# Rows of unread TensorE products ahead of the first expert tile and of the first dense group

### What does this kernel compute?

```python
state = alpha[:, :, t, :, None] * state + einsum('bhd,bhe->bhde', k_t, v_t)   # stage 1, 768 steps
x = q . state                                                                 # 3072 tokens x 384
e = argmax(x @ w_gate)                                                        # stage 2, one expert a token
x = gate_w * eom * (relu(x @ w1[e]) @ w2[e])
out = ((x @ mw1) * (x @ mw2)) @ mw3 @ mw_out                                  # stage 3
```

### Which lines change?

A helper issues n products of 128x128 by 128x384 from the resident `wo` into bank 6, which nothing reads. 54 stand ahead of the first tile, with waits for seven `wp_high` and seven `wp_low` parts before them; 40 stand ahead of the first dense group, and the two waits for `wp` move up before them.

```diff
+            def idle_products(n):
+
+                for _ in range(n):
+                    t.matmul(bank[6][:, 0:DM], lhsT=wo[:, HI, 0, 0:P], rhs=wo[:, HI, 1, :], start=True, stop=True)
+
             pe.wait_ge(tables, 1)
             pe.wait_ge(w3_high, 2 * FC)
             pe.wait_ge(w3_low, 2 * FC)
+            pe.wait_ge(wp_high, FC - 1)
+            pe.wait_ge(wp_low, FC - 1)
+            idle_products(54)
             pe.sem_inc(tile_done, 1)
             turn_x(0)
             first_product(0, experts_of(0)[0])
...
-            turn_group(0)
             pe.wait_ge(wp_high, FC)
             pe.wait_ge(wp_low, FC)
+            idle_products(40)
+            turn_group(0)
             pe.wait_ge(weights, PIECES)
             group(0, True)
```

### What did one profiled run look like?

The page is one execution under the profiler, slowest core; times in us unless marked ns, Lnnn a source line. Parts: engine busy times, 40 slices in busy tenths (PEclk is TensorE's granted clock), DMA queues, the critical chain, the costliest instruction groups (busy, mean ns, idle before and its releaser), DMA issues.

```text
span 857.4 us, 14184 instructions
## 1 busy us (share of the span) xinstructions
PE 803.6 (94%) x4815; PEld 730.2 (85%) x4816; DVE 349.7 (41%) x563; ACT 226.0 (26%) x428; POOL 268.7 (31%) x198
## 2 busy tenths in 40 slices
PE   3999999989499999999999997699999999999998
PEld 2998899979389999999999997489888898988988
DVE  7998999774022222222222221242332323233131
ACT  1433334323022222222222221121221212223130
POOL 1465566317630626653525630310000101000000
PEclk9999999989699999999999999699999999999999
DMA  6779988537651858876648720210010111000101
GB/s 176 206 225 237 256 239 229 170 121 242 205 199 37 268 164 263 267 230 231 216 160 279 245 72 28 74 37 28 20 37 28 37 37 37 18 18 0 37 0 37
DMA packets 53521, 115.96 MB, mean 135 GB/s; under 512 B 5616, under 2 KB 33008, under 8 KB 53488
## 3 DMA queue, kind: packets, MB, share of 16 engines
q1 hardware_dynamic: 30032, 60.85, 24.8%
q0 software_dynamic: 13664, 39.33, 14.2%
q10 hardware_dynamic: 9792, 15.34, 5.7%
HBM read 63.79 MB, written 21.82 MB: 100 GB/s over the span
## 4 chain that ended last, share of the span: by engine, by line
PE 89%; issue 3%; POOL 3%; DMA 2%; DVE 2%; ACT 1%; SPq 0%; POOLq 0%; ACTq 0%; DVEq 0%
PE bank L467 65%; PE bank L412 5%; PE bank L395 3%; PE bank L414 3%; PE bank L518 3%; PE bank L432 3%; POOL sorted_x L358 2%; PE bank L424 2%; PE bank L400 2%; PE bank L492 1%; DMA xn<-sorted_x 1%; PE bank L441 1%; PE bank L562 1%; DMA qk_t<-in_qk 0%; DMA xd<-sorted_y,slot 0%
## 5 line engine op out<-in xcount | busy, mean ns | idle before, releaser
L467 PE MATMUL bank<-xdt,wt 128*128 128x512 f32 x864 | 200.4, 393 | 1.5 <-DVE xdt L970 1.5
L467 PEld LDWEIGHTS bank<-xdt,wt 128*128 128x128 f32 x864 | 163.2, 190 | 35.4 <-issue 1.9
L467 PE MATMUL bank<-wt,ht_r 128*128 x744 | 138.8, 341 | 2.4 <-DVE ht_r L839 2.4
L467 PE MATMUL bank<-wt,xt_r 128*128 x558 | 136.8, 399 | 2.0 <-DVE xt_r L934 1.4
L467 PEld LDWEIGHTS bank<-wt,ht_r 128*128 128x128 f32 x744 | 129.8, 190 | 2.9 <-issue 2.8
L322 POOL TENSOR_TENSOR wt<-stage,wt 128x1536 fp32r<-128x1536 f32 x32 | 112.0, 3502 | 52.2 <-DMA wt<-stage 51.9
L467 PEld LDWEIGHTS bank<-wt,xt_r 128*128 128x128 f32 x558 | 103.8, 191 | 23.2 <-issue 2.6
L467 PE MATMUL bank<-wp,c_r 128*128 128x384 f32 x576 | 102.7, 339 | 0.0
L467 PEld LDWEIGHTS bank<-wp,c_r 128*128 128x128 f32 x576 | 101.9, 188 | 0.5
L839 DVE TENSOR_TENSOR ht_r<-bank,ht_r 128x512 fp32r<-128x512 f32 x62 | 39.9, 685 | 127.1 <-ACT ht_r L644 127.1
L379 POOL DMA_INDIRECT xd<-sorted_y,slot x24 | 24.4, 1016 | 200.9 <-PE bank L562 112.2
(11 more groups left out here) (113 smaller groups left out, 872.3 us busy)
## 6 DMA issues: line engine op xcount, KB each, us to landing
stage<-in_stream SPq DMA_DIRECT2D x38, 768.0 KB, 5.3
wt<-stage POOLq DMA_DIRECT2D x36, 768.0 KB, 6.2
qk_t<-in_qk SPq DMA_DIRECT2D x48, 192.0 KB, 5.4
sorted_x<-zero_row SPq DMA_DIRECT2D x4, 1536.0 KB, 6.8
xn<-sorted_x ACTq DMA_DIRECT2D x31, 192.0 KB, 2.4
sorted_y<-yn ACTq DMA_DIRECT2D x31, 192.0 KB, 1.9
al_t<-in_alpha SPq DMA_DIRECT2D x48, 96.0 KB, 5.2
v_nat<-in_v SPq DMA_DIRECT2D x24, 192.0 KB, 2.8
```

The costliest lines, as they stand in the source:

```text
L467: last = t.matmul(dst, lhsT=left(l, c), rhs=right(r, c), start=c == 0 and (l, r) == (HI, HI), stop=c == blocks - 1 and l == LO)
```

### What were the times without the change?

| what | us |
|---|---|
| median of three runs (lowest, highest) | 857.48 (856.27, 859.99) |
| the profiled execution: its time, its span | 859.17, 857.4 |
| TensorE busy, whole span | 803.6 (94%) |
| TensorE waits ahead of tile 0 (to 224.58) | 10.34 |
| last product of the expert tiles ends | 533.84 |
| last gather of the first dense group lands | 544.23 |

### What was predicted before the run?

The prediction took TensorE to bound the kernel and summed 857.5 + 6.8 (first addition, net) - 0.5 (first dense group) = 863.8 us. It gave 8 times in 10 between 861.3 and 866.0.

### Faster or slower?

Change in run time: +0.88%.

Twenty runs of each kernel on the chip: 865.36 us after (862.17 to 870.23), 857.7 us before (853.82 to 863.26). The ratio is 1.0088, 95% interval 1.0067 to 1.011: slower by 7.7 us. The time is inside the range of the prediction (861.3 to 866.0) and 1.6 us above its 863.8.

What follows compares the result with a forecast made beforehand.

Steps and rivals of the forecast that it cites:

- The products start near 223.6, behind the scatters: Ahead of tile 0: the 54 products start near 223.6, not 214.2, since ScalarE reaches wp_high_part(6) only behind its scatter wait.
- They cost 11.4 us: Ahead of tile 0: the 54 products take 9.5 us at full clock, and the lower level adds 1.9.
- The first product starts 9.9 us later: At tile 0: its first product starts at 236.8 in place of 226.88, 9.9 us later.
- 2.0 come back from the clock and 1.1 from tile 2's load, since the transfers have ended by then: First tiles: tile 0's product at full clock, about 4.1 for 6.16, gives back 2.0; tile 2's load wait of 1.09 goes.
- the net: First tiles: 6.8 us later after what comes back, passed on by the TensorE-bound tiles.
- The second addition costs nothing, and the clock falls before the group: First dense group: 40 products fill 7.0 us until the first transpose, free; the clock falls before or about when it starts.
- 0.5 us come back there: First dense group: 0.5 us counted as gain, where a held clock with quicker transposes would give back 2.5.
- The strongest way out, with a clock held into the group worth 2.5 us: Clock up 1 us earlier in the 54, held through gathers, first tiles regain another microsecond: 859.8; within 0.5%, chance 0.13.

### Why was the prediction right?

The kernel became 7.7 us slower (857.7 to 865.36 us, ratio 1.0088) because 54 unread products were put behind the very wait that they were to fill. They wait for seven `wp` parts; ScalarE makes the seventh only behind its own wait for the 24 scatters and the issue of tile 0's load. So TensorE still idled 9.00 us (10.34 before), then ran the 54 for 12.38 us, with tile 0 standing in SBUF. Moving only the seventh part ahead of that wait in ScalarE's list, with the first addition as it is and without the second, let the same 54 products start 1.25 us behind TensorE's earlier work, and the time was back at that of the kernel before (ratio 0.9987, interval 0.996 to 1.0014).

- *The products start near 223.6, behind the scatters.* Right. They began 1.59 us after the load of tile 0 was issued; the prediction's 223.6 was 1.5 after it. The place is the cause: the same 54 moved to the start of the wait, into another bank, gave ratio 1.0 (0.9972 to 1.0027); the two waits without products gave 1.002 (0.999 to 1.0051); half of the products gave 1.0034 (1.0009 to 1.0058), more than the early placement's middle and less than the full row's 1.0081.
- *They cost 11.4 us.* In the profile 12.38, with the lower clock for some 6 us and not 4; in the trace of the first addition alone 11.07, with it for some 3 us. The term was a microsecond small for the one and 0.3 large for the other.
- *The first product starts 9.9 us later.* 10.9 by the two profiles (15.70 - 4.78 from the load's issue).
- *2.0 come back from the clock and 1.1 from tile 2's load, since the transfers have ended by then.* Right: the 18 products of tile 0 took 4.40 us in place of 6.16, so 1.8, and the wait of 1.09 was gone, for tile 2's load took 2.4 us in place of 6.9. That wait is not a firm term, though: it was also absent in two traces of kernels without any product at tile 0. From the load of tile 0 to the last tile's store the net was 6.8 predicted and 7.7 in the traces (319.97 - 312.27); kernels with unchanged products there spread over 1.9 us (310.37 to 312.27).
- *The second addition costs nothing, and the clock falls before the group.* Right: alone it gave ratio 1.0001 (0.997 to 1.0033). The 40 products ended just before the first transpose, the clock held through the transposes and fell at about 552, when the group started.
- *0.5 us come back there.* Not in the profiled execution: the group started 0.35 us nearer to the last store (12.55 us behind it, 12.90 before), its transposes being quicker, but its 72 products took 0.83 more (19.47 against 18.64). That small term had the wrong sign in this execution. With the second addition alone the 72 took 18.80, and without it, at the lower clock, 18.57 to 19.21: no run shows either a gain or a loss from the 40 alone.
- *The strongest way out, with a clock held into the group worth 2.5 us.* The size was right, the condition was not met by the change. With the second addition alone and 20 more products between and behind the transposes the clock held, the 72 took 16.60, and the group and all behind it came to 2.3 us less in the trace; the ratio was 0.9973 (0.9946 to 1.0).

The 7.7 us up to the last tile's store and 0.5 behind it make 8.2 in the traces; the medians differ by 7.7. The forecast was 6.3 over the kernel before, so it was 1.4 us low: the row of 54 and the small term at the group each missed by about a microsecond in the same direction, and the range was wide enough for both.

What a right placement would have gained is also answered. The same 54 products from the start of the wait bring nothing that can be measured. When 7 more filled that wait to its end, tile 0's 18 products took 4.36 us, but the load of tile 2, asked for 2.2 us earlier, took 9.02 us in place of 6.88; TensorE waited 3.22 us for it and lost the clock in that wait (ratio 1.0011, 0.9982 to 1.004). In all four traces with tile 0 at the upper clock right behind its landing, that load took 7.5 to 9.2 us. That the load of 9.02 us was slowed by the second expert's weights is read from the DMA engines' share (0.77 to 1.00 in the stretches of 2 us until it lands) and was not tried by moving those transfers. With all waits filled (tile 0, last tile, dense group) the kernel took 854.86 us against 858.31 (ratio 0.9971, 0.9943 to 0.9999).

### What carries over to other kernels?

Work meant for a wait must be free to start when the wait starts. Look not only at how long the wait is, but at the semaphore that releases the new work, and at what stands ahead of it on the list of the engine that raises it. A row of unread products that starts late costs its length beyond the wait, minus what comes back: here 12.38 us of products, 7.7 us in the end. Holding the clock over a wait took 2 us off the first 72 products of the dense group (16.60 in place of 18.64), and only where products stood up to the group's start; at tile 0 it bought nothing in the whole time: the load of tile 2, asked for earlier, took longer, and TensorE waited for it.

### What did the runs show of the hardware?

- The same wait cost the clock in some executions and not in others. After 54 early products, 3 transposes and a wait of 1.40 us tile 0 ran its 18 products in 5.97 us in one trace (granted clock 0.71, then 0.50), and in 4.36 and 4.37 us in two others. Ahead of the last tile's second product TensorE waits 2.4 us: without unread products there, the 24 products behind it took 5.84 to 6.03 us in ten traces and 4.42 and 4.43 in two.
- The time until the clock rose also differed: rows of 54 late products took 12.38 us in one trace and 11.07 in another, of two kernels that are alike up to there. The Trainium skill, "TensorE: Matmul & The Clock Gate", section "Part 1: The HAM clock gate (the "warmup" mystery)", says that the number of matmuls at the lower clock varies from run to run of one kernel. These two traces agree.
- The Trainium skill, "TensorE: Matmul & The Clock Gate", section "Loop structure matters more than you think", has it that copying a result out of PSUM between blocks of matmuls does not cost the clock, where the next matmuls follow immediately. Here TensorE waits 1.40 us for the two copies of tile 0: the profile after kept the clock over that wait (18 products in 4.40 us), the trace with 5.97 us did not. The page's own case is the one behind it: in the kernel before, TensorE goes on while the results of tiles 0 and 1 are copied, and the granted clock is 1.00 throughout 232 to 244, as the page says.
- The clock came back under the 20 products between and behind the transposes alone: it was 0.50 in 540 to 544, 0.76 in 544 to 546 and 1.00 in 546 to 548.
- A load of one tile of `sorted_x` (192 KB) took 2.3 to 2.5 us for tile 0 in three traces, and up to 9.2 us for tile 2, in stretches where the 16 DMA engines were 0.84 to 1.00 busy (with ScalarE's order changed, 240 to 250).
- Much of the kernel's spread of several microseconds comes from ahead of the change: the load of tile 0 was issued anywhere from 220.06 to 226.92. The two latest (226.13, 226.92) had a granted clock of 0.95 in the first 205 us. All others had 0.98 and still spread from 220.06 to 224.98, so the clock is not the whole cause, and the rest stays open.
